# Gated layers of an attention and gated feed-forward kernel: another order of the instructions in the h stage, waits for v by pairs of token tiles

**Profiler page.** The page is one execution under the profiler, slowest core; times in us unless marked ns, Lnnn a source line. Parts: engine busy times, 40 slices in busy tenths (PEclk is TensorE's granted clock), DMA queues, the critical chain, the costliest instruction groups (busy, mean ns, idle before and its releaser), DMA issues.

```text
span 904.2 us, 29908 instructions
## 1 busy us (share of the span) xinstructions
PE 796.3 (88%) x13477; PEld 735.4 (81%) x13477; DVE 508.1 (56%) x705; ACT 385.1 (43%) x517; POOL 306.0 (34%) x475
## 2 busy tenths in 40 slices
PE   3877788988989897787898989999899998999987
PEld 3766677867878786666778989999899998999987
DVE  3869555657566553232447468624775348654474
ACT  1222433433434444343555166712756127661464
POOL 4088888078086188820012200212003020030200
PEclk9969998989999998799999999999999999999989
DMA  9899666387576443634260010100101000100001
GB/s 116 112 116 123 109 110 110 74 142 99 101 117 118 77 110 92 165 71 71 63 186 1 1 36 18 44 1 1 36 18 44 1 24 12 47 16 1 1 0 44
DMA packets 236219, 59.37 MB, mean 66 GB/s; under 512 B 226336, under 2 KB 231356, under 8 KB 236092
## 3 DMA queue, kind: packets, MB, share of 16 engines
q1 hardware_dynamic: 173948, 47.94, 26.4%
q10 hardware_dynamic: 62144, 9.51, 7.9%
HBM read 43.01 MB, written 14.42 MB: 64 GB/s over the span
## 4 chain that ended last, share of the span: by engine, by line
PE 64%; POOL 8%; issue 7%; DVE 7%; ACT 5%; DMA 4%; SPq 4%; ACTq 1%; DVEq 0%; POOLq 0%
PE p L1019 36%; PE p L670 11%; DVE stage L1300 4%; PE p L768 3%; PE p L828 2%; PE p L1111 2%; POOL t_pair L451 2%; POOL prod L448 2%; PE p L778 2%; PE p L794 2%; PE p L813 2%; PE p L735 2%; POOL s_sb L434 2%; POOL prod L431 2%; SPq L350 2%
## 5 line engine op out<-in xcount | busy, mean ns | idle before, releaser
L448 POOL TENSOR_TENSOR prod<-t_pair 128x30 f32<-128x30 f32 (+9 forms) x180 | 102.5, 570 | 82.9 <-DMA t_pair<-m_scratch 68.8
L1318 POOL TENSOR_TENSOR big<-stage,big 128x1024 fp32r<-128x1024 f32 x12 | 28.8, 2396 | 282.8 <-DVE stage L1258 282.8
L451 POOL TENSOR_TENSOR t_pair<-t_pair,prod 128x30 f32<-128x30 f32 (+9 forms) x180 | 111.6, 620 | 14.1
L1019 PE MATMUL p<-xs,w 128*128 128x384 f32 x560 | 113.0, 340 | 0.1
L1019 PE MATMUL p<-wo,big 128*128 128x320 f32 x576 | 94.2, 323 | 12.9 <-DVE big L1222 12.9
L1019 PEld LDWEIGHTS p<-wo,big 128*128 128x128 f32 x576 | 90.2, 198 | 15.9 <-issue 13.5
L1019 PE MATMUL p<-wsg_hi,big 128*128 128x384 f32 x384 | 100.1, 340 | 2.5 <-POOL big L1318 2.5
L1019 PEld LDWEIGHTS p<-xs,w 128*128 128x128 f32 x560 | 100.1, 189 | 1.7 <-ACT stage L1199 1.3
L1019 PEld LDWEIGHTS p<-wsg_hi,big 128*128 128x128 f32 x384 | 70.8, 190 | 2.8 <-POOL big L1318 2.8
L1300 DVE SCALAR_TENSOR_TENSOR stage<-tmp,cols,stage 128x768 f32<-128x768 f32 x48 | 48.9, 1019 | 33.8 <-ACT stage L1207 32.9
L1183 ACT ACTIVATE big<-tmp 128x768 fp32r<-128x768 f32 x16 | 13.5, 846 | 99.8 <-DVE tmp L1278 99.8
(11 more groups left out here) (147 smaller groups left out, 1644.2 us busy)
## 6 DMA issues: line engine op xcount, KB each, us to landing
raw_r<-in_r_dram SPq DMA_DIRECT2D x48, 80.0 KB, 3.6
vp<-in_v_dram ACTq DMA_DIRECT2D x96, 40.0 KB, 2.2
x_scratch<-y_t SPq DMA_DIRECT2D x48, 80.0 KB
out_dram<-stage SPq DMA_DIRECT2D x12, 320.0 KB, 2.3
m_scratch<-n_t SPq DMA_DIRECT2D x48, 64.0 KB
t_pair<-m_scratch SPq DMA_DIRECT2D x6, 512.0 KB, 4.8
t_scratch<-t_pair SPq DMA_DIRECT2D x6, 512.0 KB, 4.5
t_sb<-t_scratch SPq DMA_DIRECT2D x24, 128.0 KB, 3.7
```

Source lines behind the costliest of these rows:

```text
L448: pool.tensor_tensor(p_v, tp[:, 0:s, s:s + 1].to_broadcast([PAIRS, s, n]), tp[:, s:s + 1, s + 1:C].to_broadcast([PAIRS, s, n]), ALU.mult). ...
L451: pool.tensor_tensor(tp[:, 0:s, s + 1:C], tp[:, 0:s, s + 1:C], p_v, ALU.add).then_inc(elim, 1)
L1019: last = pe.matmul(out_of(p, half), l, r, start=step == 0 and first, stop=step == steps - 1 and not part)
L1318: pool.tensor_tensor(dst, src, hi.bitcast(F32), ALU.subtract).then_inc(sem_, 1)
```

**Timings so far.**

| | us |
|---|---|
| median of 3 runs | 905.45 (904.89 to 907.9) |
| the profiled execution, its own time | 905.94 |
| its span | 904.2 |
| PE busy | 796.3 (88%) |
| DVE busy | 508.1 (56%) |
| ACT busy | 385.1 (43%) |
| POOL busy | 306.0 (34%) |
| transfer to the output, from issue to landing, median of 12 | 2.3 |

**Computes.**

```python
def reference(...):
    attn_out = _attn_ref(r, k, v, w, a, b)          # recurrent state, token by token
    x = attn_out.transpose(0, 2, 1, 3).reshape(B, S, H * D)
    x = _moe_ref(x, w_in, g_ln, w_sg, b_sg, w_out)
    return _moe2_ref(x, w_in2, conv_w, w_out2)

def _moe_ref(x, w_in, g_ln, w_sg, b_sg, w_out):
    h = gelu_tanh(x @ w_in)                          # 320 -> 1024
    u, v = h[..., :512], h[..., 512:]
    v_n = (v - mean(v)) / sqrt(var(v) + 1e-6) * g_ln
    v_s = einsum('ts,bsd->btd', w_sg, v_n) + b_sg[None, :, None]
    return x + (u * v_s) @ w_out                     # 512 -> 320

def _moe2_ref(x, w_in, conv_w, w_out):
    h = maximum(x @ w_in, 0)                         # 320 -> 1024
    conv_out = sum over k of conv_w[k] * hp[:, k:k + S]   # 3 taps along the sequence, padded by 1
    return (h * sigmoid(conv_out)) @ w_out           # 1024 -> 320
```

**Modification.** ScalarE's order in the h loop becomes relu(f), tap(f), sig(f-1), hi(f-2), and the loop is one turn shorter. VectorE's becomes low(f-2), conv(f), mul(f-1). Before the h loop ScalarE takes a Sigmoid of one column into a new small tile. The waits of s for v become one for each pair of token tiles, in the first half of the first product. In the last batch the third y copy goes to a part of `tmp` and no longer waits for a transfer.

```diff
-    under_wo = ... + 24 + 3 * 8 + 2 * S + 40 + (TT - 1) * S + S
+    under_wo = ... + 24 + 4 * 8 + 2 * S + 32 + (TT - 1) * S + S
...
+        g.warm = sb("warm", [P, 1])
...
-        sb("gap", [P, 40])
+        sb("gap", [P, 32])
...
+        def y_place(b, n):
+            if b == B - 1 and n == 2:
+                return gd[:, 0, 0:2 * DM].rearrange("p (n d) -> p n d", d=DM)
+            return ys[:, n % 2]
...
-                    sp.dma_start(rows, ys[:, n % 2]).then_inc(y_sent[n % 2], 16)
+                    sp.dma_start(rows, y_place(b, n)).then_inc(y_sent[n % 2], 16)
...
                 for f in range(FT):
-                    if f == 0:
-                        pe.wait_ge(v_lo, (b + 1) * (TT // 2))
                     def terms(half):
                         for t in range(TT):
+                            if f == 0 and half == 0 and t % 2 == 0:
+                                pe.wait_ge(v_lo, b * (TT // 2) + t // 2 + 1)
...
-                for f in range(F2 + 3):
-                    if f >= 3:
-                        act.wait_ge(h_mul, b * F2 + f - 2)
-                        act.activation(hg[:, 0, f - 3, :], cv[:, (f - 3) % 3], ACT.Copy).then_inc(h_hi, 1)
+                act.activation(g.warm[:], cols[:, 0:1], ACT.Sigmoid)
+                for f in range(F2 + 2):
                     if f < F2:
                         p, free = wait_full(act, b, ("h", f))
...
+                        if f >= 3:
+                            act.wait_ge(h_mul, b * F2 + f - 2)
                         act.activation(as_two(hp[f % 3][:, 1:S + 1]), two(p, P, HS), ACT.Relu).then_inc(free, 1)
-                    if 1 <= f <= F2:
-                        act.wait_ge(h_conv, (b * F2 + f) * 2)
-                        act.activation(cv[:, (f - 1) % 3], cv[:, (f - 1) % 3], ACT.Sigmoid).then_inc(h_sig, 1)
-                    if f < F2:
                         wait_taken(act, b, ("h", f))
                         if f >= 3:
                             act.wait_ge(h_lo, b * F2 + f - 2)
                         act.activation(cv[:, f % 3], hp[f % 3][:, 0:S], ACT.Copy, scale=taps[:, 0, f:f + 1]).then_inc(h_tap, 1)
+                    if 1 <= f <= F2:
+                        act.wait_ge(h_conv, (b * F2 + f) * 2)
+                        act.activation(cv[:, (f - 1) % 3], cv[:, (f - 1) % 3], ACT.Sigmoid).then_inc(h_sig, 1)
                     if f == F2 and b + 1 < B:
                         take_x(b + 1, 0)
+                    if f >= 2:
+                        act.wait_ge(h_mul, b * F2 + f - 1)
+                        act.activation(hg[:, 0, f - 2, :], cv[:, (f - 2) % 3], ACT.Copy).then_inc(h_hi, 1)
...
-                    act.wait_ge(y_sent[n % 2], b * (16 * Y_USES[n % 2]) + 16 * (n // 2) + 1)
-                    act.activation(ys[:, n % 2], two(p, P, DM), ACT.Copy).then_inc(free, 1)
+                    if not (b == B - 1 and n == 2):
+                        act.wait_ge(y_sent[n % 2], b * (16 * Y_USES[n % 2]) + 16 * (n // 2) + 1)
+                    act.activation(y_place(b, n), two(p, P, DM), ACT.Copy).then_inc(free, 1)
...
                 for f in range(F2 + 2):
+                    if f >= 2:
+                        dve.wait_ge(h_hi, b * F2 + f - 1)
+                        low(hg[:, 1, f - 2, :], cv[:, (f - 2) % 3], hg[:, 0, f - 2, :], h_lo)
                     if f < F2:
                         k = f % 3
...
-                    if f >= 2:
-                        dve.wait_ge(h_hi, b * F2 + f - 1)
-                        low(hg[:, 1, f - 2, :], cv[:, (f - 2) % 3], hg[:, 0, f - 2, :], h_lo)
                     if 1 <= f <= F2:
```

More of the change, by code:

```diff
@@ L70, in room @@
         return -(-words // 8) * 8
-    under_wo = (2 * NF + 1) * F + room(4 * S + 4) + P + room(NS) + 24 + 3 * 8 + 2 * S + 40 + (TT - 1) * S + S
+    under_wo = (2 * NF + 1) * F + room(4 * S + 4) + P + room(NS) + 24 + 4 * 8 + 2 * S + 32 + (TT - 1) * S + S
     under_big = 2 * FT * DM + (2 * NK - 1) * S + TT * S
```

**Effect.** New time over old: 0.9913, so faster.

| | us |
|---|---|
| before, median of 19 runs | 906.38 |
| changed, median of 19 runs | 899.75 |
| ratio | 0.9913, interval 0.9892 to 0.9934 |
| the profiled execution of the changed kernel | 899.85 (span 898.1) |

The ratio makes 7.9 us (6.0 to 9.8) of gain. 903.5 was forecast, a gain of 1.9, too small to tell from none: the likeliest case was wrong in its sum, though most of its waits came as described. Two later comparisons, on two chips, gave 0.9948 (0.9915 to 0.998) and 0.9941 (0.9911 to 0.9972), about 5 us.

A forecast was written before the change was run, and what follows sets the result against it. The prediction took TensorE to set the end, with only its waits and their clock effects to be had. Terms +3.1 (h stage), -3.6 (pairs) and -1.4 (last copy) sum to -1.9, against median 905.45: 903.5 us, range 898.5 to 907.5.

The forecast's parts named there:

- what the h stage would lose to its new waits and the clock behind them: Four h stages: new TensorE waits at h5 and y6, with clock falls, make 179.7 us against 176.6, +3.1 us.
- The h stage without a clock fall: First Relu to next batch's v at full clock: 43.54 us, 0.75 longer than the old stage's 42.79.
- The clock: TensorE's clock falling to 1.2 GHz behind new waits: three of four times 1.8 at y6, 0.2 at h5; 1.5 a batch.
- The shift of the memory gap and the two added words cost nothing: Memory layout: the moved gap and two added words were put at no cost, with no term in the sum.
- Waits by pairs: Ahead of s0 in batch 0: 1.9 us less wait and 1.7 from the clock holding, -3.6 us.
- The early Sigmoid: Table load fits between the o stage's last copy and the first Relu: cost 0, else +0.7 us a batch.
- The last copy: Last batch's third y copy no longer waits for the first copy's transfer: -1.4 us, between -0.8 and -1.4.
- B: Rival, chance 0.22: same new waits, but the clock falls in one batch at most; -6.2 to -8 us, 898.3.
- E: Rival, chance 0.06: turn stays short, h stages lose all four waits and the clock falls; 882.5 us.

The follow-up runs named there:

- x2: The changed kernel again, no edit, for a second trace: 893.35 us, ratio to before 0.9948.
- x13: The changed kernel a third time, no edit: 893.8 us, ratio to before 0.9941.
- x5: Kernel before with both new h orders, the early Sigmoid and its memory alone; waits for v and last copy as before: 897.70 us, ratio 0.9979.
- x6: Kernel before with an unused small tile and smaller gap alone, moving two tiles 32 bytes: 903.58 us, ratio 1.0007.
- x9: Kernel before with the same two tiles moved 64 bytes, nothing else: 898.51 us, one run.
- x4: Kernel before with the waits by pairs and the last copy's other place alone; h orders and memory as before: 896.32 us, ratio 0.9968.
- x1: Kernel before against itself, no edit: 904.43 us, ratio 1.0014.
- x8: The changed kernel without the early Sigmoid: 894.60 us, one run.
- x3: The changed kernel with VectorE's order in the h loop as before (conv, low, mul), ScalarE's order new: 876.66 us, ratio to before 0.9761.
- x11: The changed kernel with VectorE's order conv, low, mul up to f = 6, low first from f = 7 on: 888.71 us, one run.
- x10: The changed kernel with low first only for tile 0 (f = 2), conv, low, mul from f = 3 on: 884.55 us, ratio 0.9828.

**Why the prediction was wrong.**

Two terms failed: what the h stage would lose to its new waits and the clock behind them, put at +3.1 and measured as +0.6, and the move of two tiles in memory, put at nothing and measured as -1.5. The rest of the sum came out within the spread of the traces.

*The h stage without a clock fall: right.* 43.39 measured, 43.54 forecast; y0 at 9.05 against 9.08; turn 4.73 against 4.77; waits of 1.46 (1.8), under 0.1 at y5 as far as the rows show (0.3) and 2.41 (2.7).

*The clock: right in its frequency, a little dear in its price.* In the 16 stages of changed, x2, x13 and x5 a fall cost 1.2 to 1.5 us and came in 12 (stages of 44.6 to 44.8 against 43.39, and an end of 47.9 against 46.48). I took three of four at 1.8, and 0.2 more for a fall behind h5's wait, which never came. The 1.8 was a mean of 1.47, 1.28 and 2.72, and the last belongs to a stretch at the lower clock about twice as long, which no h stage of the changed kernel had. The mean stage is 43.39 + 1.05 = 44.44, where I had 45.04. The four h stages thus cost 4 x 44.44 - 0.6 = 177.2 against 176.6: **+0.6 in place of +3.1**. This is the term that was mis-sized most, by 2.5 us: 1.9 of it the clock (1.05 a batch for 1.5) and 0.6 the stage at full clock.

*"The shift of the memory gap and the two added words cost nothing": the step that failed in kind, a term put at nothing.* It gained 0.48 us from v to h in each of three batches (x6, x9), and x4, which lacks it, reaches h0 0.1 later than the changed kernel: 1.5 us in all. I had given no reason for the nothing, and the timeline of before shows nothing that marks the tiles as badly placed.

*Waits by pairs: right for the wait, uncertain for its clock.* Forecast -3.6, measured -2.9 and -3.9 (x4 against two traces of before), and -2.5 to -2.8 where both sides have the moved tiles (the changed kernel against x5, x6 and x9). The wait gave what was forecast, 1.9: s0 starts 2.45 sooner behind *start*, less new waits of 0.30 on the third pair and 0.25 on a Gelu in x4. What holds s0 then is not GpSimd but the Gelu of u0, whose psum slot it takes (476.26 in the changed kernel, behind its table load at 474.97). The clock gave 1.0 in the first trace of before and 2.0 in x1, where I had 1.7: I had compared batch 0 with batch 1, but in x4, without any fall, batch 0 still takes 38.43 from s0 to h0 besides the waits, and not 37.73. Those 0.7 are not the clock, and what they are stays open.

*The early Sigmoid: right.* Without it a stage is 0.85 longer (x8), 0.7 forecast, and with it the load cost nothing that the rows show.

*The last copy: right.* -1.4 forecast and measured.

*Sum.* +0.6 - 1.5 - 3.4 - 1.4 = -5.7, against 5.8 by the traces and about 5 by the two later comparisons. With 2.6 for the pairs it is 4.9. The first one says 6.0 to 9.8; what it has beyond 5.7 stays open. The stages show no place for it, and the attention part, which the change does not touch, scatters by more. That the sum of the parts comes so near the traces' 5.8 may be partly chance: each part rests on one to three traces.

*The rivals.* B's mechanism, the clock holding, is what happened in 4 of 16 stages and behind every h5 wait. Against E I had that the order puts hi6 behind sig7. It does so in x3 too, and there y6 does not wait: with VectorE's order left alone the same ScalarE order loses nearly all waits of the h stage. I had this in hand, since the old turn of 4.0 and the new of 4.77 stood side by side in the working.

**What to carry to other kernels.**

An order that brings the first tile early may lengthen each turn; compare the turn with what the consumer spends on a tile in every part of the stage, above all in the tail, where it has no other work left. Change the order on one engine at a time: here ScalarE's new order was worth some 17 us more without VectorE's. Where whole times scatter by 12 us, cut the traces at fixed instructions and compare the stages.

**What the runs showed of the hardware that was not expected.**

- Moving two tiles by 32 or by 64 bytes brought the products that read one of them from 1.42 to 1.39 us for eight matmuls, the seven that don't read it too. The cause was not found.
- Three traces of the changed kernel and x5 have 12 waits of 2.41 or 2.42 us at y6, and the lower clock followed 9 of them; it followed 3 of the 4 waits of 1.81 or 1.82 in the last batch, one of three waits of 1.74 in x11, and none in x8, whose waits were 2.42 three times and 1.81. The wait of 3.1 left the clock alone in batch 0 of both traces of before, but not in x4, x6 and x9. So the length of the wait alone does not decide. What does was not found.
- No wait of 1.46 us, nor of 1.61 ahead of s0 in the changed kernel, was seen to be followed by the lower clock. In x10, which has both, the h stages are all 40.38 or 40.39 us long.
- The lower clock did not always begin at the restart: in x1 it was there before s0, in a wait of 4.0, and in the first trace, behind a wait of 2.47, it began about a microsecond after s0 had started. In batch 3 of both traces of before it lasted about twice as long as in batches 1 and 2.
